# Turning q and k of two heads whole, splitting behind the turn, and moving the halves to one stack

**Trace summary.** The page is one execution under the profiler, slowest core; times in us unless marked ns, Lnnn a source line. Parts: engine busy times, 40 slices in busy tenths (PEclk is TensorE's granted clock), DMA queues, the critical chain, the costliest instruction groups (busy, mean ns, idle before and its releaser), DMA issues.

```text
span 1121.7 us, 17096 instructions
## 1 busy us (share of the span) xinstructions
PE 1095.4 (98%) x6128; PEld 927.2 (83%) x6128; DVE 647.5 (58%) x1483; ACT 428.3 (38%) x819; POOL 324.2 (29%) x379
## 2 busy tenths in 40 slices
PE   4999999999999999999999999999999999999998
PEld 4777787778768888888889998988888888899997
DVE  5888888888956554454455578743433433433432
ACT  4888888888834332232233232211111111111111
POOL 4867676767775300000000048440000000000000
PEclk9999999999999999999999999999999999999999
DMA  6443434243234000000000013110010010010101
GB/s 133 98 102 65 97 76 85 65 96 84 52 94 150 1 1 1 1 1 1 1 1 1 1 51 119 57 39 0 1 38 1 1 38 1 1 38 1 29 1 29
DMA packets 92705, 46.18 MB, mean 41 GB/s; under 512 B 58832, under 2 KB 84432, under 8 KB 92624
## 3 DMA queue, kind: packets, MB, share of 16 engines
q1 hardware_dynamic: 92624, 45.10, 16.3%
HBM read 30.93 MB, written 4.72 MB: 32 GB/s over the span
## 4 chain that ended last, share of the span: by engine, by line
PE 90%; DVE 6%; ACT 2%; issue 1%; DMA 1%; SPq 0%; ACTq 0%; DVEq 0%
PE ps_h L938 33%; PE ps_y L964 33%; PE ps_scores L833 8%; PE ps_o L917 8%; PE ps_pt L847 5%; PE ps_rem L804 3%; DVE neg_max L669 1%; DVE act_out L712 1%; DVE g_lo L725 1%; PE ps_rem L852 1%; DVE g_hi L722 1%; ACT mid L562 1%; DVE mid L709 1%; DMA k_stack<-k_stack 0%; ACT q_stack L506 0%
## 5 line engine op out<-in xcount | busy, mean ns | idle before, releaser
L938 PE MATMUL ps_h<-x_halves,w_late 128*128 128x512 f32 (+1 forms) x1440 | 316.0, 368 | 0.0
L938 PEld LDWEIGHTS ps_h<-x_halves,w_late 128*128 128x128 f32 x1440 | 263.7, 188 | 36.2
L565 ACT ACTIVATE act_out<-ps_h 128x512 f32<-128x512 f32 (+1 forms) x80 | 44.5, 556 | 330.8 <-PE ps_h L938 327.6
L964 PE MATMUL ps_y<-g_hi,w_late 128*128 128x512 f32 (+1 forms) x480 | 146.7, 368 | 2.9 <-DVE g_lo L725 2.9
L964 PE MATMUL ps_y<-w_late,g_hi 128*128 128x512 f32 x432 | 142.2, 390 | 0.0
L716 DVE TENSOR_TENSOR act_out<-ps_h,act_out 128x512 f32<-128x512 f32 (+1 forms) x80 | 51.0, 638 | 145.8 <-ACT act_out L565 145.8
L669 DVE TENSOR_REDUCE neg_max<-ps_scores 128x1 f32<-128x576 f32 x144 | 103.3, 753 | 44.2 <-PE ps_scores L833 43.7
L722 DVE CAST g_hi<-act_out 128x512 fp32r<-128x512 f32 (+1 forms) x160 | 74.5, 466 | 90.4 <-PE ps_y L964 87.1
L382 POOL TENSOR_SCALAR prob<-prob,row_inv 128x576 f32<-128x576 f32 x144 | 106.2, 749 | 69.9 <-DVE row_inv L701 66.7
L725 DVE TENSOR_TENSOR g_lo<-act_out,g_hi 128x512 fp32r<-128x512 f32 (+1 forms) x160 | 120.6, 754 | 5.5
L515 ACT ACTIVATE expd<-ps_scores,neg_max 128x576 f32<-128x576 f32 x144 | 102.1, 742 | 45.5 <-DVE neg_max L669 45.5
(11 more groups left out here) (88 smaller groups left out, 1612.8 us busy)
## 6 DMA issues: line engine op xcount, KB each, us to landing
k_stack<-k_stack SPq DMA_DIRECT2D x32, 288.0 KB, 4.0
w_raw<-in_moe_w_in_dram SPq DMA_DIRECT2D x24, 256.0 KB, 2.8
w_raw<-in_moe_w_out_dram SPq DMA_DIRECT2D x24, 256.0 KB, 3.0
out_dram<-xy SPq DMA_DIRECT2D x18, 256.0 KB, 3.0
qk_raw<-in_q_dram SPq DMA_DIRECT2D x15, 288.0 KB, 4.1
qk_raw<-in_k_dram SPq DMA_DIRECT2D x15, 288.0 KB, 4.7
v_keys<-in_v_dram SPq DMA_DIRECT2D x32, 128.0 KB, 2.2
w_raw_late<-in_moe_w_in_dram SPq DMA_DIRECT2D x8, 256.0 KB, 5.3
```

What stands on the lines that cost most here:

```text
L938: last = nc.tensor.matmul(ps_h[:, c % 2, 0:width], w_in_block(w, c, kt), x_halves[:, x, kt, 0:width], start=kt == 0 and (w, x) == (0, 0), ...
L964: last = nc.tensor.matmul(o, stays, moves, start=c == 0 and (w, g) == (0, 0), stop=c == NC - 1 and (w, g) == (1, 0))
```

**Old kernel.**

| what | value |
|---|---|
| time, median of 3 | 1125.1 us |
| profiled execution: its own time / its span | 1123.62 us / 1121.7 us |
| TensorE matmul, busy | 1095.4 us (98%) |
| VectorE / ScalarE / GpSimd, busy | 647.5 / 428.3 / 324.2 us |
| chain that ended last, by engine | PE 90%, DVE 6%, ACT 2% |
| granted TensorE clock, 40 slices | 9 tenths or more in each |
| DMA, mean over the span | 41 GB/s |

**Task.**

```python
scores = q @ k.T / 8                              # per batch and head
thresh = max(scores, -1) - tau
scores = where(scores >= thresh, scores, -1e9)
attn   = exp(scores - max(scores, -1))
attn   = attn / (sum(attn, -1) + 1e-9)
x      = attn @ v                                 # (2304, 512) over all heads
h = x @ w_in                                      # first layer
g = where(h >= 1, h, where(h <= -1, 0, (h + 1)**2 / 4))
x = g @ w_out
h = x @ w2_in                                     # second layer
out = (h - tanh(h)) @ w2_out
```

**Patch.** Both heads of q (or k) are loaded side by side, so one transpose turns the raw values of two heads: four turns of three transposes a pair. ScalarE copies a turn to `turned` (q scaled), GpSimd splits `turned` into `high` and `low`, with the two heads on the two halves of the partitions. Ten DMAs a pair move the halves into one `stack`: four (`k_moved`) make the swapped k, six (`kq_moved`) make k, q and the last 64 queries of the second head. The first two tiles take their scores directly from `high` and `low`, with four matmuls over 64 partitions for each bank. For the first pair ScalarE and VectorE make the halves out of PSUM, and three of the ten moves go out from ScalarE's queue. The turns of a pair come 16 to 10 tiles before its first tile and the splits 12 to 6 tiles before it; `p == 1` has places of its own. Semaphores, some weight splits and the order of loads follow. The diff, cut to its core:

```diff
-    QK_LOADS, V_LOADS = 2 * 16, 4 * 16
+    QK_LOADS, V_LOADS = 4 * 16, 4 * 16
+    K_MOVES, KQ_MOVES = 4 * 16, 6 * 16
+    DIRECT_TILES = 2
...
         with ExitStack() as att:
-            qk_raw = sb(att, "qk_raw", [NB, 2, 2, 2 * NBT, D])
-            qk_halves = sb(att, "qk_halves", [NB, 2, 2 * NBT, 2 * D])
-            q_stack = sb(att, "q_stack", [P, 2, 2, QW], F32R)
-            k_stack = sb(att, "k_stack", [P, 2, 2, 2, S], F32R)
+            qk_raw = sb(att, "qk_raw", [NB, 2, 2, NBT, 2, D])
...
+            turned = sb(att, "turned", [P, 2, S])
+            high = sb(att, "high", [P, 2, S], F32R)
+            low = sb(att, "low", [P, 2, S], F32R)
...
+            stack = sb(att, "stack", [P, 2, 2, 3 * S + 2 * REM], F32R)
...
-        def prep_bank(y, prologue):
-            return (ps_rem, ps_o, ps_pt[:, 0, :], ps_pt[:, 1, :])[y % 4] if prologue else ps_rem
+        def turn_bank(p, y):
+            bank = (ps_pt[:, 0, :], ps_pt[:, 1, :], ps_o, ps_rem)[y] if p < 2 else ps_rem
+            return bank[:, PREP_AT:PREP_AT + HALF]
...
         def prep_part(y):
 
-            return (1, 1, 0, 0)[y // 2], y // 2 % 2, y % 2
+            return y // 2, slice(y % 2 * HALF, (y % 2 + 1) * HALF)
...
+        def turn_tiles(p):
+            first = TPP * p
+            if p == 1:
+                return [(0, 0)] * 4
+            return [(first - 16 - p % 2 + 2 * y, 0) for y in range(4)]
+        def split_tiles(p):
+            first = TPP * p
+            if p == 1:
+                return (0, 0, 0, 2, 2, 2)
+            return [first - p % 2 + d for d in (-12, -12, -10, -8, -8, -6)]
...
+        def move(queue, p, part, head, to_part, cols, at, moved):
+            src = (high, low)[part].rearrange("p x c -> p (x c)")
+            queue.dma_start(
+                stack[D * to_part:D * to_part + D, p % 2, head,
+                      at:at + cols.stop - cols.start].bitcast(F32),
+                src[D * head:D * head + D, cols].bitcast(F32)).then_inc(moved, 16)
+        def move_kq_part(queue, p, part):
+            for head in range(2):
+                move(queue, p, part, head, part, slice(0, 2 * S), S, kq_moved)
+            move(queue, p, part, 1, part, slice(S + 4 * P, 2 * S), 3 * S + REM, kq_moved)
...
+            def load_qk(p):
+                par = p % 2
+                if p >= 2:
+                    sp.wait_ge(prep_turned, 4 * (p - 1))
                 for x in range(2):
-                    sp.dma_start(qk_raw[:, par, x].rearrange("p (h t) d -> p h t d", h=2),
-                                 qk_view[x][p]).then_inc(qk_loaded[par], 16)
-            def load_v(p, par, wait=True):
-                if wait:
-                    wait_apart(sp, o_ready, 2 * p - 2, sp_passed)
+                    for head in range(2):
+                        sp.dma_start(qk_raw[:, par, x, :, head, :], qk_view[x][p][:, head]
+                                     ).then_inc(qk_loaded[par], 16)
...
-            def swap_k(p, par):
-                wait_apart(sp, prep_stacked, 8 * p + 4, sp_passed)
-                for src, dst in ((0, D), (D, 0)):
-                    sp.dma_start(k_stack[dst:dst + D, par, :, 1, :].bitcast(F32),
...
+            def halves_ready(p, which, part):
+                if p == 0:
+                    sp.wait_ge((first_hi_done, first_lo_done)[part], (2, 4)[which])
+                else:
+                    sp.wait_ge(split_done, 6 * (p - 1) + (3, 6)[which])
+            def move_k(p):
+                if p >= 2:
+                    sp.wait_ge(scores_ready, TPP * (p - 1))
+                for part in range(2):
+                    halves_ready(p, 0, part)
+                    for head in range(2):
+                        move(sp, p, part, head, 1 - part, slice(0, S), 0, k_moved)
+            def move_kq(p):
+                for part in range(0 if p else 1, 2):
+                    halves_ready(p, 1, part)
+                    move_kq_part(sp, p, part)
 
...
+            for head in range(2):
+                sp.dma_start(qk_raw[:, 0, 0, :, head, :], qk_view[0][0][:, head]).then_inc(
+                    first_loaded, 16)
             sp.dma_start(tau_col[:], tau.partition_broadcast(P)).then_inc(tau_loaded, 16)
...
+            load_qk(1)
+            for p in range(NPAIR):
+                move_k(p)
+                if 0 < p < NPAIR - 2:
+                    load_qk(p + 2)
+                move_kq(p)
+                load_v(p)
+                if p == 0:
+                    load_qk(2)
+                if p in (0, 1, 2, NPAIR - 2):
+                    load_chunk((0, 1, 2, NPAIR - 2).index(p))
...
-            def split_qk(b, p, x):
-                pp, par = PPB * b + p, p % 2
...
-                hi = qk_halves[:, which, rows, 0:D]
...
-                                        ALU.mult).then_inc(qk_hi_done, 1)
-                pool.wait_ge(qk_hi_done, 4 * pp - 4 + x + 1)
-                nc.gpsimd.tensor_tensor(qk_halves[:, which, rows, D:2 * D], raw, hi,
-                                        ALU.subtract).then_inc(qk_lo_done, 1)
+            def split_qk(p, part):
+                which, piece = part // 3, part % 3
+                done = 6 * (p - 1) + part
+                if piece == 0:
+                    pool.wait_ge(prep_copied, 4 * (p - 1) + (2, 4)[which])
+                    pool.wait_ge(k_moved, K_MOVES * p)
+                    pool.wait_ge(kq_moved, KQ_MOVES * p)
+                    if p == 1:
+                        pool.wait_ge(scores_ready, DIRECT_TILES)
+                    nc.gpsimd.tensor_scalar(high[:, which, :], turned[:, which, :], 1.0, 1.0,
+                                            ALU.mult, ALU.mult).then_inc(split_done, 1)
+                    return
+                cols = slice((piece - 1) * HALF, piece * HALF)
+                pool.wait_ge(split_done, done - piece + 1)
+                nc.gpsimd.tensor_tensor(low[:, which, cols], turned[:, which, cols],
+                                        high[:, which, cols], ALU.subtract).then_inc(split_done, 1)
 
...
+            def first_high(y):
+                which, cols = prep_part(y)
+                act.wait_ge(prep_turned, y + 1)
+                if which == 0:
+                    nc.scalar.activation(high[:, which, cols], turn_bank(0, y), ACT.Copy).then_inc(
+                        first_hi_done, 1)
                 else:
...
+                    nc.scalar.activation(high[:, which, cols], turn_bank(0, y), ACT.Identity,
+                                         scale=q_scale[:, 0:1]).then_inc(first_hi_done, 1)
+            def copy_turn(p, y):
+                which, cols = prep_part(y)
+                act.wait_ge(prep_turned, 4 * p + y + 1)
+                if y % 2 == 0 and p >= 2:
+                    act.wait_ge(split_done, 6 * (p - 2) + (3, 6)[which])
+                src = turn_bank(p, y)
+                if which == 0:
+                    nc.scalar.activation(turned[:, which, cols], src, ACT.Copy).then_inc(
+                        prep_copied, 1)
+                else:
+                    nc.scalar.activation(turned[:, which, cols], src, ACT.Identity,
+                                         scale=q_scale[:, 0:1]).then_inc(prep_copied, 1)
...
+                    qk_loaded[0], 16)
+            for y in range(4):
+                if y == 2:
+                    act.wait_ge(tau_steps, 3)
+                first_high(y)
+            act.wait_ge(first_hi_done, 4)
+            move_kq_part(act, 0, 0)
...
+            for y in range(4):
+                which, cols = prep_part(y)
+                dve.wait_ge(first_hi_done, y + 1)
+                if which == 0:
+                    nc.vector.tensor_tensor(low[:, which, cols], turn_bank(0, y),
+                                            high[:, which, cols], ALU.subtract).then_inc(
+                                                first_lo_done, 1)
...
+            def turn_prep(p, y):
+                which, cols = prep_part(y)
...
+                if p == 0:
+                    pe.wait_ge(qk_loaded[0] if which else first_loaded, QK_LOADS // 2)
                 else:
-                    pe.wait_ge(qk_lo_done, 4 * (PPB * b + p) - 4 + y // 2 + 1)
+                    pe.wait_ge(qk_loaded[p % 2], QK_LOADS * (p // 2 + p % 2) +
+                               (0 if p % 2 else QK_LOADS // 2))
                 for t in range(3):
-                    last = nc.tensor.transpose(
-                        bank[:, PREP_AT + t * NB:PREP_AT + (t + 1) * NB],
-                        qk_halves[:, which, head * NBT + 3 * piece + t, :], ident[0:NB, 0:NB])
+                    raw = qk_raw[:, p % 2, which, 3 * (y % 2) + t]
+                    last = nc.tensor.transpose(bank[:, t * NB:(t + 1) * NB],
+                                               raw.rearrange("p h d -> p (h d)"),
+                                               ident[0:NB, 0:NB])
                 last.then_inc(prep_turned, 1)
...
+            def queries(head, r):
```

(176 more changed lines are left out.)

**Estimate beforehand.** The prediction took TensorE's own work to set the attention stage's pace, with VectorE next, some 12% away. From 1125 us it took 20 for halved transposes and 3 at the start, and added 3 for waits: 1105 us, range 1094 to 1118.

**After the run.** Change in run time: +0.54%.

The changed kernel takes 1130.1 us, the median of 5 runs (1129.61 to 1133.09), against 1124.8 us before in the same comparison: a ratio of 1.0054, with a 95% interval of 1.0041 to 1.0066. The forecast was 1105 us. The profiled execution took 1132.44 us, with a span of 1130.6 us; it is the second longest of the five.

A forecast was written before the change was run, and what follows sets the result against it.

The forecast's parts named there:

- This nearly fits; I charge 3 us for waits: Moves of each pair in attention: ten issues take 7.3 us of some 18 us, late landing up to 9 us; 3 us lost.
- the strongest way to slower: Six late moves queued behind loads land 2.5 us late for 15 pairs: 37 us, about 1139 us; chance of slower 0.11.
- near 16 us: Start of attention: third tile, at 19.38 us before, waits for ten moves and starts near 16 us, 3 us gained.
- 0.148 us each: Transposes of q and k inside the loop: 180 fall away over 15 pairs, 26.6 us of TensorE time, 20 us counted.
- the last quarter: Attention stage: of 26.6 us only three quarters, 20 us, counted, since VectorE would be some 96% busy and its round a chain.
- gain of 3 us forecast for the start: Start of attention: direct tiles skip the wait for split and swap, third tile near 16 us instead of 19.38: 3 us gained.
- near 9: Start of attention: first scores need only load, four turns and halves, so start near 9 us instead of 14.46 us.

**Why the prediction was wrong.**

**The main cause: moves that wait for splits that wait for moves.** The change keeps one copy of the high and low halves. The split of the next pair may not begin before the ten moves of this pair have landed, and its own moves cannot be issued before it ends. This ring takes 18.65 us a pair on average from 116 us on and 20.0 us before that, and TensorE, freed of half its turns, needs less than 17.7. So TensorE waits at the first scores of every second pair, 3.1 us at the fourth pair and 1.2 to 1.9 us each from the sixth on. With a second copy of the halves, and the same moves, bytes and queue, the kernel took 1117.0 us and not 1130.1 us, and from 120 us on neither TensorE nor GpSimd waited for moves. These 13.1 us are the largest part of the miss.

Where the time is lost shows in the scores of the 53rd and 54th tiles, in the kernel before, the changed one and the one with the second copy:

```profile
121.74 1.93 PE L833 MATMUL ps_scores<-k_stack,q_stack 128*128 128x288 f32 x14
```

```profile
132.51 1.93 PE L897 MATMUL ps_scores<-stack 128*128 128x288 f32 x14
```

```profile
124.29 1.93 PE L906 MATMUL ps_scores<-stack 128*128 128x288 f32 x14
```

There the changed kernel is already 10.8 us behind the kernel before and 8.2 us behind the one with the second copy; at the end of these executions it is 8.9 and 15.6 us (by the medians 5.3 and 13.1 us). So the loss against the kernel before is made in the first 130 us. Later the ring only takes the gain away: two pairs last 37.4 us, as before the change (37.2 us), where they could last 35.35 us.

**The step that failed** is "This nearly fits; I charge 3 us for waits". It held the landing of the six late moves against the five tiles before the pair's first scores, as if the splits stood at the places that the change gives them. They did not stay there: GpSimd waited 39.3 us for moves in 180 us, began eight splits late by 4.9 us on average, and the next moves were issued late with them. A transfer that frees a buffer has two readers of its end, and the prediction followed only one. The direction was named as the strongest way to slower (late moves at every pair, 1139 us), and the waits came at every second pair.

The Trainium skill, in "Perfetto Trace Analysis", section "Optimization Strategy", says that the same gap repeated over a stretch, on the engine that should be full, can mean that memory is short for another buffer. The trace agrees as far as the number of buffers goes: the repeated gap of 1.2 to 1.9 us went when a second buffer was given. Memory itself was not short, since the second copy lies in a tile that stands idle during attention.

**The backlog at the start.** The prediction put the start of the third tile "near 16 us" and counted 3 us as gained: it started at 18.01 us, 1.1 us earlier than before (19.09 us in the same view). But the forecast stopped there. The second pair's moves queue behind the first pair's ten moves and its v loads, the loads for two more pairs and a weight chunk; from 12 to 36 us the transfers moved 210 GB/s on average without a pause, against 156 GB/s with pauses before, and the tenth tile waited 4.3 us (windows from 12 to 36 us, before and after; the last three columns are clock, DMA share and GB/s):

```profile
12.00:36.00 24.00, 15.90 (x105) 14.48 (x106) 17.97 (x59) 13.80 (x29) 18.57 (x24) 1.00 0.70 156
```

```profile
12.00:36.00 24.00, 13.92 (x75) 12.57 (x73) 14.68 (x48) 11.37 (x22) 9.83 (x13) 0.97 1.10 210
```

By the nineteenth tile the early start had become a delay of 4.8 us (before, then after):

```profile
52.26 1.30 PE L833 MATMUL ps_scores<-k_stack,q_stack 128*128 128x288 f32 x8
```

```profile
57.09 1.28 PE L897 MATMUL ps_scores<-stack 128*128 128x288 f32 x8
```

With the second copy in place, issuing only the fourth pair's loads later brought the wait at the tenth tile from 5.8 to 1.3 us and the time from 1117.0 to 1113.7 us.

**The gain of the halved turns was mis-sized.** The prediction priced 180 transposes at "0.148 us each", 26.6 us, and counted 20 us of it. With the second copy, making every turn twice cost 11.7 us, 0.78 us a pair. The turns that went, of three transposes each, stood right behind other transposes and had cost the chain 0.25 us each, not 0.44. VectorE, which was to eat the last quarter, did not: with the second copy it was busy 56.0 of 60 us (240 to 300 us), and still TensorE held 94% of the chain of waits from 190 to 231 us and VectorE 3.5%.

**The sum closes.** Of the 25 us between forecast and result, the ring accounts for 13.1, the backlog for 3.3 and the smaller gain for 8.3 (20 less 11.7): 24.7 us. The gain of 3 us forecast for the start and the 3 us charged for waits cancel in the forecast. That hides two misses: even with both repairs, the second copy and the later loads, no gain was left of the start (the nineteenth tile at 53.03 us, 52.26 before), and after it next to nothing was waited for. Each term is a difference of medians, and the executions of a kernel lie 1 to 6 us apart, so a sum that closes this well is in part luck too. What was right: the halved busy time, an early first tile (8.94 us, forecast "near 9"), and that nothing behind attention changed, so that attention's loss reached the end (from the first output matmul of the first layer to the end it took 790.0 us before and 789.9 after).

**What to carry to other kernels.**

When a transfer reads a buffer that a compute engine refills, write down the whole ring (fill, issue, landing, next fill) and compare it with the pace of the busiest engine; room before the consumer's deadline is not enough. A gap that repeats at the first use of a buffer is the sign, and a second buffer, if only a tile that stands idle in this stage, is the test; here it was the cure as well. And price removed instructions by what they add to the chain at their place, not by busy time over count, which for short pipelined matmuls here was 0.44 us against 0.25 us for a group of three.

**What the runs showed of the hardware.**

A wait of TensorE can cost more than its own length. From 26 to 40 us, where it was busy 8.74 of 14 us, the granted clock fell to 0.81 in the changed kernel; before the change, busy 11.28 us, it stayed at 1.00 (windows, before and after: stretch, busy us and count of TensorE, its weight loads, VectorE, ScalarE, GpSimd, then clock, DMA share, GB/s):

```profile
26.00:40.00 14.00, 11.28 (x91) 9.84 (x92) 12.61 (x45) 11.66 (x26) 13.03 (x18) 1.00 0.60 138
```

```profile
26.00:40.00 14.00, 8.74 (x52) 8.03 (x51) 8.20 (x27) 6.77 (x15) 5.54 (x7) 0.81 0.88 178
```

A mean of 0.81 is a stretch spent in part at the lower of the two levels, 1.2 and 2.4 GHz. The six us in which TensorE works again after its wait at the tenth tile, and the six us after them, in the changed kernel:

```profile
36.00:42.00 6.00, 5.54 (x26) 5.17 (x28) 3.67 (x12) 2.28 (x5) 5.37 (x7) 0.53 0.28 89
42.00:48.00 6.00, 6.00 (x52) 4.64 (x53) 5.56 (x19) 4.98 (x10) 5.71 (x9) 1.00 0.86 187
```

The count of TensorE's matmuls is 26 at 0.53 and 52 at 1.00, and eight transposes of the same form took 1.91 us at 38.03 us and 1.04 us at 43.66 us. The Trainium skill, in "TensorE: Matmul & The Clock Gate", section "What's actually happening", says that the throttled level is the default and that activity releases it; the trace agrees, the clock fell where TensorE had waited and was 1.00 again from 120 us on. With the second copy of the halves, TensorE busy 58.7 of 60 us, it was 1.00 from 60 to 120 us, where the changed kernel had 0.94. What the clock alone cost was not separated from the waits by a run. An estimate from the windows: after its waits at the fourth and the sixth pair the changed kernel's clock was 0.83 from 76 to 86 us and 0.84 from 110 to 120 us, where it was 1.00 with the second copy; 0.17 and 0.16 of ten us each are some 3 of the 13.1 us. The clock column does not show everything: it says 1.00 at 18 us, yet eight scores matmuls took 2.26 us there and 1.29 us at 44.56 us. No row shows the cause.
